# Forty-eight products on zeroed memory ahead of the first level of a linear-attention and MLP kernel

## Chip, cores and metric

The kernel runs on one core of a Trainium2 chip. The metric is the device time of one execution in microseconds, as the median of the runs.

## What is computed

The reference chains three stages on float32 data. First a gated linear attention over 4 batches, 8 heads, 768 steps and head size 48; then a token mix of rank 32 with an up and a down product (384 to 1536 to 384); then a gated MLP with a normalised spatial product.

```python
# attention, per batch and head
for t in range(S):
    state = alpha[t][:, None] * state + outer(k[t], v[t])
    y[t] = q[t] @ state
# first MLP
u = x + (x^T @ U @ V)^T
x = u + relu(u @ w_ch1) @ w_ch2
# second MLP
h = relu(x @ w_in); u, v = halves(h)
v = (v - mean(v)) / sqrt(var(v) + 1e-6)
out = (u * (w_spatial @ v + b_spatial)) @ w_out
```

## The kernel before

The attention turns the recurrence into levels: within chunks of 128 steps, level n scores queries against keys in blocks of size 1, 1, 2, 4 and so on, and keys and queries are scaled by totals of the decays between levels. Each batch has two groups of four heads, g = 0 and 1. The six levels below `MASKED` each make one set of small products, `square_scores` (line 778), 32 columns against weights of 32 columns, 96 records in the trace. The two levels behind them use line 826 (32 columns) and line 838 (64 columns, 48 records), and then come transposes of keys (L853), key-value products (L866), the output products (L883 and L892), the token mix (L916) and the turned copies (L931).

Batches are staggered: while one batch goes through the first MLP on TensorE (up at L901 and L962, down at L989 to L991, three float32r products per tile pair, high and low halves), the attention of the next is woven in by a planner (`SLOTS`) at fixed points of the written order. Batch 0 has nothing to be woven into. Its levels come first, and there group 1 works in a space of its own, `side_space`, laid over memory and PSUM banks that later stages use: its score banks are `ZB[0]` to `ZB[2]`, the main space's are `SB[0]` to `SB[2]`.

The order at the start is written out by hand for each engine, and each engine takes it in order:

- SyncE issues loads: queries, decays, masks and keys of group 0, then queries, decays and keys of group 1, then weights, values and the rest. No load waits for TensorE there.
- TensorE waits for `zeroed_s` to be 4 and runs a loop over the six levels, each with `first_level` of group 0 and of group 1. A product waits for the group's keys (`ld_k`), the queries spread by ScalarE (`qd_ready`) and the keys scaled by VectorE (`k_ready`).
- VectorE clears the masked score tiles `Ad` and the end of a PSUM bank in each space (L1678 and L1679), makes the decay totals of group 0 (`totals`, L1384), and then in `first_level` takes the masked scores out of PSUM (`take`, L1397), scales keys (`scale_k`, L1377) and queries (L1454). Then it does the same for group 1, and then one level after another for both.
- ScalarE spreads the queries (`spread`, L1080): level 0 of group 0, level 1 of group 0 once level 0 has been scored, level 0 of group 1, the total copies into PSUM of both groups (`total_copies`, L1117; for group 1 they go into `ZB[0]` and `ZB[2]`), and so on.
- GpSimd clears `Qd`, `A` and `St` and scales queries from level 2 on (L670). The down weights' high part `w2h` ([128, 12, 384], float32r) is first written by GpSimd at L678, after 63 us, when the stage behind the levels has begun.

The first half of the memory of `w2h` is not used before that; its second half stages three pieces of the up weights (`early`), and `w2l`, the tile behind it, holds the side space's keys.

Of the kernel before, what the change touches and what calls it, by code (L numbers as in the profile page):

```python
# [7 lines left out]
F32 = mybir.dt.float32  # L8
# [5 lines left out]
P = 128  # L14
# [55 lines left out]
TILE = 384  # L70
# [161 lines left out]
def build(nc, q, k, al, v, u_w, v_w, w1, w2, win, wst, wout, bias, ident_d, mask_d, out):  # L232
# [3 lines left out]
    with ExitStack() as ctx:  # L236
# [3 lines left out]
        def place(name, shape, offset, dt=F32):  # L240

            t = nc.alloc_sbuf_tensor_at(name, shape, dt, offset=base + offset)
            return t, offset + -(-4 * int(np.prod(shape[1:])) // 32) * 32

        def ps(name):
            return ctx.enter_context(nc.psum_tensor(name, [P, 512], F32))

        def sem(name):
            return ctx.enter_context(nc.semaphore(name))
# [6 lines left out]
        V_in, _ = place("V_in", [RANK3, SEQ], o)  # L256
# [13 lines left out]
        early, _ = place("early", [P, STAGE * PIECE], o + 2 * 4 * DB * FF1 + 4 * STAGE * PIECE)  # L270
# [4 lines left out]
        w2h, o = place("w2h", [P, F1B, DM], o, F32R)  # L275
# [54 lines left out]
        x2, _ = place("x2", [P, DB, SEQ], at_xn)  # L330
        x2l, _ = place("x2l", [P, DB, SEQ], at_xn, F32R)
# [5 lines left out]
        winf, _ = place("winf", [P, DB, FF2], o)  # L337
        winl, o = place("winl", [P, DB, FF2], o, F32R)
        BF, _ = place("BF", [P, 7, HS, TH], o)
# [9 lines left out]
        AF, _ = place("AF", [P, 7, HS, HF], o)  # L349
        AL, o = place("AL2", [P, 7, HS, HF], o, F32R)  # L350
        gf, _ = place("gf", [P, FGB, SEQ], o)
        gl, o = place("gl", [P, FGB, SEQ], o, F32R)
        partial, _ = place("partial", [P, FGB, SEQ], o)
# [4 lines left out]
        wof, _ = place("wof", [P, FGB, DM], o)  # L358
# [14 lines left out]
        ZB = [ps(f"ZB{i}") for i in range(DB)]  # L373
# [77 lines left out]
        gl_done = sem("gl_done")  # L451

        passed = sem("passed")
        stored = [sem(f"stored{i}") for i in range(2)]


# [15 lines left out]
        def read(eng, plan, j, b, e=None):  # L472

            e = e or plan.groups[j][3][-1]
            eng.wait_ge(two_read[e], plan.count(e) * b + plan.count(e, j))

        def space(a, g):
            return side_space if isinstance(a, int) and a == 0 and g == 1 else main_space
# [32 lines left out]
        def psum_total(w, L):  # L511

            if L == 2:

                return w.PB[0:ROWS, 0:FLAT // (2 * L)]
            bank, first = (w.SB[0], 0) if L == 4 else (w.SB[2], 0 if L == 8 else FLAT // 8)
            return bank[0:ROWS, first:first + FLAT // L]
# [139 lines left out]
        def _(pool):  # L657
# [15 lines left out]
            def split(n):  # L673

                where, loaded, value = slot(n)
                pool.wait_ge(loaded, value)
                _, hi, lo = WEIGHTS1[n]
                nc.gpsimd.tensor_copy(hi, where).then_inc(w2_hi, 1)  # L678
                pool.wait_ge(w2_hi, n - W1_PIECES + 1)
                nc.gpsimd.tensor_tensor(lo, where, hi.bitcast(F32), ALU.subtract).then_inc(w2_lo, 1)  # L680

            def split_low(n):


                pool.wait_ge(w_hi, n + 1 - STAGE)
                _, hi, lo = WEIGHTS1[n]
                nc.gpsimd.tensor_tensor(lo, slot(n)[0], hi.bitcast(F32), ALU.subtract).then_inc(w2_lo, 1)
# [34 lines left out]
            def gate_low(b):  # L722
                for n, (_, f0, h) in enumerate(GATED):
                    for f in range(f0, f0 + FP):
                        pool.wait_ge(gh_done, NHALF * FGB * b + FP * n + f - f0 + 1)
                        t = slice(h * TH, (h + 1) * TH)
                        nc.gpsimd.tensor_tensor(gl[:, f, t], gf[:, f, t], gh[:, f, t].bitcast(F32), ALU.subtract  # L727
                                                ).then_inc(gl_done, 1)
# [44 lines left out]
        def _(pe):  # L773
# [123 lines left out]
            def split_product(dst, weights, moving, pairs, total):  # L897

                for n, (w, m) in enumerate(pairs):
                    for x, y in ((0, 0), (1, 0), (0, 1)):  # L900
                        last = nc.tensor.matmul(dst, weights(x, w), moving(y, m), start=(n == 0 and x == y == 0),  # L901
                                                stop=(n == total - 1 and y == 1))
                return last
# [72 lines left out]
            def down(b, f):  # L976
# [5 lines left out]
                for d in range(DB):  # L982
# [7 lines left out]
                    nc.tensor.matmul(bank, w2l[:, i, cols], hi, start=False, stop=False)  # L990
                    nc.tensor.matmul(bank, w2h[:, i, cols], lo, start=False, stop=(i == F1B - 1)).then_inc(z_done, 1)  # L991

            def two_group(b, j, first):
                stage, i, h, _, _, at = TWO.groups[j]
                bank = TB[at]
                th = slice(h * TH, (h + 1) * TH)
                last_use, wrapped = TWO.last_use(j)
                if not wrapped:
                    read(pe, TWO, last_use, b)
                elif not first:  # L1000

                    read(pe, TWO, last_use, b - 1)
                else:

                    pe.wait_ge(h_lo, NF * BATCH)
                    if bank in ZB:
                        pe.wait_ge(z_read, NU * (BATCH - 1) + NU - DB + ZB.index(bank) + 1)
                if stage == "v":
                    pe.wait_ge(win_lo, DB)

                    pe.wait_ge(x2_lo, DB * (b + 1))
                    last = split_product(bank[:, 0:FG],
                                         lambda x, d: (x2h, x2l)[x][:, d, i * P:(i + 1) * P],
                                         lambda y, d: (winh, winl)[y][:, d, FG:FF2], [(d, d) for d in range(DB)], DB)
                elif stage == "g":
                    last = split_product(bank[:, 0:TH],
                                         lambda x, d: (winh, winl)[x][:, d, i * P:(i + 1) * P],
                                         lambda y, d: (x2h, x2l)[y][:, d, th], [(d, d) for d in range(DB)], DB)
                elif stage == "s":
                    k = SEVEN.index(i)  # L1020
                    fp = slice(h * P, (h + 1) * P)
                    pe.wait_ge(b_lo, SPLIT_B.index(k) + 1)
                    pe.wait_ge(ah_done, 7 * b + k + 1)
                    for m in range(HS):
                        for y, w in enumerate((BH[k][:, m, :], BL[:, k, m, :])):
                            nc.tensor.matmul(bank[:, 0:TH], AH[:, k, m, fp], w, start=(i in OPENS and m == y == 0),  # L1026
                                             stop=False, skip_group_check=True)
                    pe.wait_ge(al_done, 7 * b + k + 1)
                    for m in range(HS):
                        last = nc.tensor.matmul(bank[:, 0:TH], AL[:, k, m, fp], BH[k][:, m, :],  # L1030
                                                start=False, stop=(m == HS - 1), skip_group_check=True)
                else:
                    pe.wait_ge(wo_lo, 1)
                    rows = slice(i * P, (i + 1) * P)
                    gates = NHALF * FGB * b + (NHALF * FGB if i < HS else 3 * FP)
                    pe.wait_ge(gh_done, gates)
                    for f in range(FGB):
                        for w in (woh, wol):
                            nc.tensor.matmul(bank[:, 0:DM], gh[:, f, rows], w[:, f, :], start=(f == 0 and w is woh),  # L1039
                                             stop=False, skip_group_check=True)  # L1040

                    pe.wait_ge(gl_done, gates)
                    for f in range(FGB):
                        last = nc.tensor.matmul(bank[:, 0:DM], gl[:, f, rows], woh[:, f, :], start=False,
                                                stop=(f == FGB - 1), skip_group_check=True)
                last.then_inc(two_done, 1)

            pe.wait_ge(zeroed_s, 4)
            with pe.Fori(0, MASKED) as n:
                for g in range(GROUPS):  # L1050
# [17 lines left out]
            for j in range(TWO.n):  # L1068
                two_group(0, j, True)
# [5 lines left out]
        def _(act):  # L1075
# [35 lines left out]
            def total_copies(g):  # L1111
                w = space(0, g)

                act.wait_ge(tot_ready[g], 4)
                act.wait_ge(zeroed_s, 4)
                for L in (4, 8, 16):
                    nc.scalar.copy(psum_total(w, L), w.tot[L]).then_inc(tot_psum[g], 1)  # L1117

# [241 lines left out]
        def _(dve):  # L1360
# [311 lines left out]
            def aggregate(b, i):  # L1672
                dve.wait_ge(stat_done, NT * b + i + 1)
                dve.sem_inc(passed, 1)
                nc.vector.bn_aggr(mv[:, i, :], stats[:, i, :]).then_inc(mv_done, 1)

            for w in (main_space, side_space):
                nc.vector.memset(w.Ad[:, :, :, :], 0.0).then_inc(zeroed_s, 1)  # L1678
                nc.vector.memset(w.KVB[:, UNITS * BLOCK:512], 0.0).then_inc(zeroed_s, 1)  # L1679
# [97 lines left out]
```

## Time and profile before

| | |
|---|---|
| median of 2 runs | 728.48 us (728.19 and 728.77) |
| span of the profiled execution, first to last instruction | 723.9 us |
| TensorE products busy | 697.6 us (96%) |
| VectorE, ScalarE, GpSimd busy | 394.7, 340.2, 213.5 us |
| granted TensorE clock, mean | 1.000 |

The span leaves out what lies around the first and the last instruction; the profiled execution is one of those that the runs stand for, and its own time is not listed beside them, so the difference of 4.3 to 4.9 us to the two runs is what can be said of it. Busy times are sums over the whole span and don't tell which engine is late in a given stage. PEclk is the clock that the records report as granted, in tenths of full speed in the page's slices and as a share in the windows.

### The profile page before, as it was taken

The page shows a single profiled execution, that of the slowest core. Times are in us where ns is not written, and L with a number is a line of the kernel's source. Part 1 is how long each engine was busy: PE and PEld are TensorE (multiplying, and loading weights), DVE is VectorE, ACT ScalarE, POOL GpSimd, SP SyncE. Part 2 cuts the span into 40 slices and gives each one's busy share as a digit, 9 for nine tenths or more (in the row PEclk, how much of TensorE's full clock was granted, in tenths as well). Part 3 has the DMA queues.
Part 4 walks back from the last instruction along what each step waited for, and adds up shares of the span by engine and source line. Part 5 has one row for each costly group of instructions (what it writes and reads, how often), then busy time and mean ns, then how long its engine had stood idle before and what let it go on. Part 6 is the DMA issues. An engine that isn't in the chain of part 4 may idle for free.

```text
span 723.9 us, 25699 instructions
## 1 busy us (share of the span) xinstructions
PE 697.6 (96%) x11336; PEld 661.9 (91%) x11336; DVE 394.7 (55%) x666; ACT 340.2 (47%) x575; POOL 213.5 (29%) x143
## 2 busy tenths in 40 slices
PE   2799999999999999999999999999999999999998
PEld 2688989899899999999999999999998998999998
DVE  6898766546645644755552415125834842871671
ACT  5987655463654454555453332335523432532422
POOL 6704660410540310350220331461360060043022
PEclk9999999999999999999999999999999999999999
DMA  8415410411301221401100341011110101101001
GB/s 359 170 48 182 150 46 4 152 49 37 122 11 39 86 79 39 156 3 47 36 3 3 116 139 64 32 44 56 65 45 23 66 23 43 65 0 65 0 0 65
DMA packets 16524, 49.48 MB, mean 68 GB/s; under 512 B 1616, under 2 KB 9552, under 8 KB 15920
## 3 DMA queue, kind: packets, MB, share of 16 engines
q1 hardware_dynamic: 16432, 48.09, 19.1%
q8 instruction: 77, 1.26, 0.7%
q14 instruction: 15, 0.12, 0.1%
HBM read 38.65 MB, written 9.44 MB: 66 GB/s over the span
## 4 chain that ended last, share of the span: by engine, by line
PE 90%; DVE 3%; ACT 1%; issue 1%; DVEq 0%
PE HB L901 25%; PE ZB L989 7%; PE ZB L991 7%; PE ZB L990 7%; PE SB L901 6%; PE SB L1026 5%; PE SB L778 4%; PE ZB L901 4%; PE SB L883 2%; PE SB L1030 2%; PE ZB L1039 2%; PE ZB L1026 2%; PE SB L892 2%; PE SB L1039 2%; PE SB L838 1%; DVE K L1377 1%
## 5 line engine op out<-in xcount | busy, mean ns | idle before, releaser
L1557 DVE SCALAR_TENSOR_TENSOR hid_lo<-HB,hid_hi 128x384 fp32r<-128x384 f32 x92 | 51.2, 557 | 138.3 <-ACT hid_hi L1233 137.8
L1233 ACT ACTIVATE hid_hi<-HB 128x384 fp32r<-128x384 f32 x92 | 45.3, 492 | 157.6 <-PE HB L901 157.4
L989 PE MATMUL ZB<-hid_hi,w2h 128*128 128x384 f32 x288 | 98.2, 341 | 0.0
L901 PE MATMUL HB<-uh,w1h 128*128 128x384 f32 x276 | 97.7, 354 | 0.2 <-DVE ul L1553 0.2
L991 PE MATMUL ZB<-hid_lo,w2h 128*128 128x384 f32 x288 | 96.5, 335 | 0.0
L990 PE MATMUL ZB<-hid_hi,w2l 128*128 128x384 f32 x288 | 96.3, 334 | 0.0
L901 PE MATMUL HB<-uh,w1l 128*128 128x384 f32 x276 | 92.5, 335 | 0.2 <-issue 0.2
L901 PE MATMUL HB<-ul,w1h 128*128 128x384 f32 x276 | 92.5, 335 | 0.0
L1080 ACT COPY Qd<-Q 48x768 f32<-48x768 f32 x84 | 73.2, 871 | 14.2 <-POOL Q L670 5.2
L727 POOL TENSOR_TENSOR gl<-gf,gh 128x384 fp32r<-128x384 f32 x32 | 33.6, 1048 | 144.1 <-ACT gh L1273 143.8
L670 POOL TENSOR_TENSOR Q<-Q,bk 112x768 f32<-112x768 f32 x14 | 25.5, 1824 | 162.9 <-ACT Qd L1080 162.9
L778 PEld LDWEIGHTS SB<-Qd,K 112*32 112x32 f32 x4032 | 42.0, 116 | 22.6 <-issue 17.2
L670 POOL TENSOR_TENSOR Q<-Q,small 112x768 f32<-112x768 f32 x26 | 42.7, 1641 | 65.3 <-PE SB L826 31.2
L778 PE MATMUL SB<-Qd,K 112*32 112x32 f32 x4032 | 46.7, 205 | 13.3 <-DMA K<-in_k 9.3
L1377 DVE TENSOR_TENSOR K<-K,small 112x768 f32<-112x768 f32 x26 | 48.8, 1877 | 16.8 <-PE SB L838 9.5
L989 PEld LDWEIGHTS ZB<-hid_hi,w2h 128*128 128x128 f32 x288 | 54.0, 188 | 0.9
L1649 DVE BATCH_NORM_STATS2 stats<-vf 128x6 f32<-128x512 f32 x24 | 16.5, 692 | 69.8 <-ACT vf L1277 69.8
L901 PEld LDWEIGHTS HB<-uh,w1h 128*128 128x128 f32 x276 | 51.7, 187 | 2.9 <-DVE ul L1553 0.3
L990 PEld LDWEIGHTS ZB<-hid_hi,w2l 128*128 128x128 f32 x288 | 54.1, 188 | 0.0
L991 PEld LDWEIGHTS ZB<-hid_lo,w2h 128*128 128x128 f32 x288 | 54.1, 188 | 0.0
L901 PEld LDWEIGHTS HB<-uh,w1l 128*128 128x128 f32 x276 | 51.9, 188 | 0.5 <-issue 0.5
L901 PEld LDWEIGHTS HB<-ul,w1h 128*128 128x128 f32 x276 | 51.8, 188 | 0.0
(269 smaller groups left out, 1519.4 us busy)
## 6 DMA issues: line engine op xcount, KB each, us to landing
Q<-in_q SPq DMA_DIRECT2D x8, 768.0 KB, 5.8
AL<-in_al SPq DMA_DIRECT2D x7, 768.0 KB, 4.6
K<-in_k SPq DMA_DIRECT2D x7, 768.0 KB, 4.4
Vt<-in_v SPq DMA_DIRECT2D x8, 576.0 KB, 3.8
mid<-x2s SPq DMA_DIRECT2D x8, 576.0 KB, 3.5
x<-mid SPq DMA_DIRECT2D x4, 1152.0 KB, 5.2
out<-o_sb SPq DMA_DIRECT2D x24, 192.0 KB, 1.8
x2s<-in_w SPq DMA_DIRECT2D x9, 384.0 KB, 4.3
```

Of the source, the lines that this page charges most:

```text
L670: nc.gpsimd.tensor_tensor(qq, qq, t.broadcast_to([ROWS, FLAT // (2 * L), L]), ALU.mult).then_inc(q_ready[g], 1)
L727: nc.gpsimd.tensor_tensor(gl[:, f, t], gf[:, f, t], gh[:, f, t].bitcast(F32), ALU.subtract).then_inc(gl_done, 1)
L778: last = nc.tensor.matmul(bank[j * BLOCK:(j + 1) * BLOCK, u * BLOCK:(u + 1) * BLOCK], keys[:, first_key:first_key + BLOCK], queries[:, u, ...
L901: last = nc.tensor.matmul(dst, weights(x, w), moving(y, m), start=(n == 0 and x == y == 0), stop=(n == total - 1 and y == 1))
L989: nc.tensor.matmul(bank, w2h[:, i, cols], hi, start=(i == 0), stop=False)
L990: nc.tensor.matmul(bank, w2l[:, i, cols], hi, start=False, stop=False)
L991: nc.tensor.matmul(bank, w2h[:, i, cols], lo, start=False, stop=(i == F1B - 1)).then_inc(z_done, 1)
L1026: nc.tensor.matmul(bank[:, 0:TH], AH[:, k, m, fp], w, start=(i in OPENS and m == y == 0), stop=False, skip_group_check=True)
L1080: nc.scalar.copy(space(a, g).Qd[0 if first else n % 2][r, :, hh, :].rearrange("p u (n l) -> p u n l", l=block_size(n)), targets(Q[g][r, :] ...
L1233: nc.scalar.activation(hid_hi[:, i % HID, :], up_bank(i)[:, 0:TILE], ACT.Relu).then_inc(h_hi, 1)
L1377: nc.vector.tensor_tensor(kk, kk, t.broadcast_to([ROWS, FLAT // (2 * L), L]), ALU.mult).then_inc(k_ready[g], 1)
L1557: nc.vector.scalar_tensor_tensor(hid_lo[:, i % HID, :], up_bank(i)[:, 0:TILE], 0.0, hid_hi[:, i % HID, :].bitcast(F32), ALU.max, ALU.subtr ...
```

## The change

48 products are put in front of TensorE's wait for `zeroed_s`. They read the first two of the twelve rows of `w2h`, both as weights and as the moving operand, and write `ZB[0]`, `ZB[1]` and `ZB[2]`, with results that nobody reads. VectorE clears that memory as its first instruction. ScalarE waits for the last of them before the total copies of group 1.

```diff
+        spare_zeroed = sem("spare_zeroed")
+        spare_done = sem("spare_done")
...
+            def spare(bank, rows, m, n):
+
+                w = w2h[rows, 0, 0:m]
+                x = w2h[rows, 0:2, :].rearrange("p a b -> p (a b)")[:, P:P + n]
+                return nc.tensor.matmul(bank[0:m, 0:n], w, x, start=True, stop=True)
+
+            def spare_products():
+
+                every, halves = slice(0, P), (slice(0, P // 2), slice(P // 2, P))
+                pe.wait_ge(spare_zeroed, 1)
+                for _ in range(12):
+                    spare(ZB[0], every, P, 512)
+                for _ in range(6):
+                    spare(ZB[0], every, P, TILE)
+                for _ in range(4):
+                    for rows, bank in zip(halves, (ZB[1], ZB[2])):
+                        spare(bank, rows, P, TILE)
+                for _ in range(6):
+                    spare(ZB[0], halves[0], P, TILE)
+                for _ in range(6):
+                    spare(ZB[0], every, 96, TILE)
+                for _ in range(5):
+                    spare(ZB[0], every, P, 256)
+                for _ in range(5):
+                    last = spare(ZB[0], every, P, P)
+                last.then_inc(spare_done, 1)
...
+            spare_products()
             pe.wait_ge(zeroed_s, 4)
...
                 act.wait_ge(zeroed_s, 4)
+                if g:
+                    act.wait_ge(spare_done, 1)
                 for L in (4, 8, 16):
...
+            nc.vector.memset(w2h[:, 0:2, :].bitcast(F32), 0.0).then_inc(spare_zeroed, 1)
             for w in (main_space, side_space):
                 nc.vector.memset(w.Ad[:, :, :, :], 0.0).then_inc(zeroed_s, 1)
```

`P` is 128 and `TILE` is 384.

## Rows read from the trace of the kernel before

**Rows 1.** The page: busy time, granted clock by slice, and the chain by engine

```profile
PE 697.6 (96%) x11336; PEld 661.9 (91%) x11336; DVE 394.7 (55%) x666; ACT 340.2 (47%) x575; POOL 213.5 (29%) x143
...
PEclk9999999999999999999999999999999999999999
...
PE 90%; DVE 3%; ACT 1%; issue 1%; DVEq 0%
```

**Rows 2.** Windows: start:end, length, busy (records) by engine, PEclk, DMA share, GB/s

```profile
0.00:46.00 46.00, 26.81 (x1443) 24.88 (x1444) 36.44 (x54) 34.33 (x50) 24.27 (x19) 1.00 0.54 209
...
20.00:40.00 20.00, 15.49 (x992) 14.15 (x986) 17.30 (x23) 17.23 (x24) 13.19 (x8) 1.00 0.33 118
...
400.00:700.00 300.00, 299.67 (x1706) 290.10 (x1705) 147.77 (x256) 110.29 (x192) 84.42 (x55) 1.00 0.15 51
```

**Rows 3.** Timeline, 0 to 30 us: start, length, engine, line, operation, tiles, [idle before]

```profile
0.98 0.70 DVE L1678 MEMSET Ad<- 128x768 f32 x1 [0.98 <-PEq L1770]
...
7.10 0.96 DVE L1384 TENSOR_TENSOR bk<-AL 112x768 f32<-112x768 f32 x1 [4.19 <-DMA AL<-in_al]
...
9.28 1.51 PE L778 MATMUL SB<-Qd,K 112*32 112x32 f32 x96 [9.28 <-DMA K<-in_k]
...
10.85 1.78 ACT L1080 COPY Qd<-Q 48x768 f32<-48x768 f32 x2 [3.87 <-PE SB L778]
11.07 1.01 DVE L1397 COPY_PREDICATED Ad<-masks,SB 128x384 f32<-128x384 uint32 x1 [0.32 <-PE SB L778]
...
15.00 1.51 PE L778 MATMUL ZB<-Qd_side,K_side 112*32 112x32 f32 x96 [4.21 <-DMA K_side<-in_k]
...
16.12 0.48 ACT L1117 COPY ZB<-bk_side 112x384 f32<-112x384 f32 x1 [0.72 <-DVE small_side L1384]
...
16.88 1.03 DVE L1397 COPY_PREDICATED Ad_side<-masks,ZB 128x384 f32<-128x384 uint32 x1
...
21.76 1.05 DVE L1397 COPY_PREDICATED Ad_side<-masks,ZB 128x384 f32<-128x384 uint32 x1 [0.29 <-DVEq L1491]
...
23.26 1.06 DVE L1397 COPY_PREDICATED Ad<-masks,SB 128x384 f32<-128x384 uint32 x1 [0.45 <-PE SB L778]
...
28.23 0.95 DVE L1377 TENSOR_TENSOR K<-K,SB 112x768 f32<-112x768 f32 x1 [0.19 <-issue]
```

**Rows 4.** Lines 778 and 838: durations min/median/max in ns, first and last start

```profile
L778 PE MATMUL SB<-Qd,K x576: 241/241/263, 9.3 to 34.2; 112*32 112x32 f32 x192
...
L778 PE MATMUL SB<-Qd,K x1152: 189/230/263, 9.3 to 89.2; 112*32 112x32 f32 x192
...
L838 PE MATMUL ZB<-Q,K_side x48: 218/311/311, 42.9 to 45.4; 48*64 48x64 f32 x48
```

**Rows 5.** Timeline of TensorE: the same two shapes, early and late

```profile
40.33 2.82 PE L838 MATMUL SB<-Q,K 48*64 48x64 f32 x48
...
84.99 1.03 PE L778 MATMUL SB<-Qd,K 112*32 112x32 f32 x96
...
97.78 1.61 PE L838 MATMUL SB<-Q,K 48*64 48x64 f32 x48
```

**Rows 6.** Timeline of TensorE, dense products and half-width ones; the page's weight loads

```profile
50.95 1.13 PE L883 MATMUL ZB<-Vt,A_side 128*64 128x48 f32 x32
...
55.75 2.47 PE L892 MATMUL SB<-St,Q 112*128 112x96 f32 x20
...
73.38 0.33 PE L990 MATMUL ZB<-hid_hi,w2l 128*128 128x384 f32 x1
73.55 0.33 PE L991 MATMUL ZB<-hid_lo,w2h 128*128 128x384 f32 x1
...
L990 PEld LDWEIGHTS ZB<-hid_hi,w2l 128*128 128x128 f32 x288 | 54.1, 188 | 0.0
```

**Rows 7.** The chain of waits at 39 us and VectorE's timeline at 40.56 us

```profile
39.06 0.58 issue
...
40.56 0.96 DVE L1377 TENSOR_TENSOR K_side<-K_side,small_side 112x768 f32<-112x768 f32 x1 [0.65 <-PE ZB L826]
```

## Prediction

> **What bounds the kernel now.** I read the page first, then the timeline of the first 46 us, then the same shapes of product early and late, then the chain of waits around 36 to 45 us. The busy table [rows 1] shows TensorE busy for 697.6 of 723.9 us, and 90% of the chain that ended last is TensorE's. So over the kernel as a whole TensorE is the bound, and whatever delays the point at which its dense part begins is paid in full at the end. The change touches only the stretch in front of that part. There TensorE is busy for 26.81 of 46 us [rows 2], against 299.67 of 300 us late in the kernel, so in the first 46 us something else is late.
>
> The timeline [rows 3] says what. TensorE sits idle until 9.28 us, when the keys have landed; its first product of 96 records ends 10.79 (9.28 + 1.51). VectorE has then been waiting 0.32 us for it (its masked copy begins at 11.07) and ScalarE 3.87 us (its query spread begins at 10.85). From there VectorE has no gap until 21.76, each instruction following the one before; ScalarE's only idle stretches in it are one of 0.72 us at 16.12, where it waits for totals that VectorE makes, and none of note after that until 29.24. So the first product of level 0 is the starting gun of two engines that are full behind it, in a fixed order. A later first product moves all of it.
>
> The second thing to see is TensorE's rate. The granted clock reads 1.00 from the first slice to the last, the higher of its levels [rows 1, 2]; the durations of identical shapes do not agree with that. The 576 records of the main group's masked-level product between 9.3 and 34.2 us last 241 ns in the median and at the least, while on the same line, with the later ones included, the shortest lasts 189 [rows 4]. The 96-record product takes 1.51 us in every early pass and 1.03 us at 84.99; the 48-record product of 48x64 takes 2.82 us at 40.33 and 1.61 us at 97.78 [rows 5]. Per record the latter is (2.82 - 0.31)/47 = 53.4 ns against (1.61 - 0.22)/47 = 29.6 ns, a ratio of 1.80. The records of its second early pass run from 311 ns down to 218 [rows 4], so the rate rose at the very end of that pass, about 45.4 us, after some 5 us in which TensorE had no gap (40.33 to 45.4). From 45.7 on everything has its late duration. So the first 45 us run at the slow rate, in spite of the column, and I go by the durations. The Trainium skill (TensorE: Matmul & The Clock Gate, section Part 1: The HAM clock gate) says an idle array runs at 1.2 GHz and sustained matmul activity lifts it to 2.4 GHz; by that rule, the ratio of 1.80 agrees, and the granted clock column doesn't.
>
> **The change part by part.** *Memset of w2h.* VectorE clears 128x768 elements ahead of its four memsets. The same size takes 0.70 us [rows 3]. VectorE then idles 4.19 us until 7.10 for the decays, so its 0.73 us (start to start) are hidden by a DMA wait; the other memsets end at 3.65 instead of 2.92, and their users start after 9 us. Without that wait it would cost 0.73. The two rows of w2h that it clears are first written for real by GpSimd, behind the level stage. Cost: 0.
>
> *The ScalarE wait on spare_done.* It stands before the side space's total copies, at 16.12 us today. The spare products precede level 0 in TensorE's own queue and ScalarE's own spread for level 1 of the first group, which it runs earlier in its order, waits for the end of that level 0; so the wait is met whenever it is reached. Behind it are queued the query spreads, but it never ends last. Cost: 0.
>
> *The spare products.* They number 12 of 512 columns, 6 of 384, 4 pairs of 384 on half the rows each, 6 of 384 on half rows, 6 of 384 with 96 outputs, 5 of 256, 5 of 128: 48 instructions, 6144 + 2304 + 3072 + 2304 + 2304 + 1280 + 640 = 18,048 columns. They start when the memset is done, 0.98 + 0.70 = 1.68, say 1.75 us. Their price at the fast rate comes from the dense stretch: starts of 128x384 products of the same type lie 173 ns apart ((74.59 - 73.38)/7; the first two of those eight stand in [rows 6]), 0.451 ns a column. Slow is 1.80 times that, 0.81 ns. All fast, they take 8.1 us; all slow, 14.7 us. The weight loads (188 ns busy each in the dense part, hidden there) I take as hidden. The pairs may run side by side: records with 64-wide weights, in turn on two halves of the array, take (1.13 - 0.22)/31 = 29 ns for 48 columns, 0.61 ns a column, where full-width ones take (2.47 - 0.28)/19 = 115 ns for 96, 1.2 ns a column [rows 6]. I take that for the pairs too, which removes 1,536 columns, 0.7 us when fast. Its other bound is no saving.
>
> How long do they run slow? The nearest row is the dense run at 40.33, which turned after about 5 us, and that value I take. Bounds: at once (0 us) and never, as the level products between 16.85 and 36.3 never did. With 5.0 us slow, 5.0/0.00081 = 6,170 columns are done; 18,048 - 6,170 - 1,536 = 10,342 columns at 0.451 ns are 4.66 us. The run is 9.66 us long and ends at 1.75 + 9.66 = 11.4. All fast it would end at 9.2, all slow at 15.2 to 16.5.
>
> *What is late then.* Level 0 of the first group begins at 11.4 instead of 9.28 and, at the fast rate, takes 1.03: it ends 12.44 instead of 10.79, which is 1.65 us later. VectorE's masked copy at 11.07 and ScalarE's spread at 10.85 move by that. The side group's keys land at 15.0 and its product is wanted by VectorE at 16.88, so this one has room. The full order behind passes the 1.65 us on to 21.8 and, by the same chain, to 36 us.
>
> *What speed behind gives back.* Between 28 and 36 us VectorE is the bound: it scales keys for 0.95 us, its masked copy stands right behind, and its only gaps are the 0.19 that it has with its own last copy [rows 3], one per level and group. Faster products buy nothing there. Where VectorE does wait for TensorE is at 11.07 (0.32), at 23.26 (0.45) and at 40.56 (0.65) [rows 3, 7]. So a rate held high until 45 us gives back at most 0.45 + 0.65 = 1.1 us behind the first product (the 0.48 of that product is in the sum already). The big saving of 1.2 us per 48x64 product falls under VectorE's and ScalarE's copies, which fill 40.56 to 45.7. I take none of it: the products of 16.85 to 36.3 were three quarters dense (15.49 of 20 us busy in 20 to 40 us [rows 2]) and ran slow to the end, and at the fast rate they would leave TensorE still more idle. The other bound is 1.1 us.
>
> **The sum** on the profiled execution: 723.9 + 0 + 0 + 1.65 - 0 = 725.55 us of span. The two timed runs lie 4.3 to 4.9 us above that span with a median of 728.48; the forecast is 728.48 + 1.65 = 730.1 us, slower by 0.2%. A measurement of this kernel can tell about 2% (14.6 us) from no change, so this is within no change.
>
> **The rivals.** *The rate stays high.* Same delay, but TensorE keeps the fast rate through the levels; the waits at 23.26 and 40.56 go. For it: a later batch's same small products run fast, though between dense ones. Against it: the slow rows to 36.3. Time: 730.1 - 1.1 = 729.0.
>
> *A small gain (the other side).* The turn comes early enough for the spares to end by about 9.3 us, when the keys land. Level 0 then starts on time and ends at 10.31, VectorE's 0.32 wait is gone, and with the rate held so are 0.45 and 0.65: 1.42 us, 727.1. It decides at an end of the spares of 9.3, which needs a slow stretch near 0. In between, each microsecond of slow stretch costs 0.44 us (1 - 0.451/0.81), so a net gain exists up to a delay of 1.1, an end near 10.9, which is a slow stretch of about 3.8 us with the rate held.
>
> *The change does not do what it says.* The zeroed products never raise the rate. 14.7 us from 1.75 end at 16.5 and level 0 takes 1.51: it ends 18.0 instead of 10.79, 7.2 us late, 735.7 us; with pairs side by side 734.4. For it: 27 us of products without a turn. Against it: those were 32 columns on 32-wide weights, the spares are as wide as the dense ones. Even this is within 2%.
>
> The Trainium skill (TensorE: Matmul & The Clock Gate, section The mechanism under Part 3: Packing small matmuls) says that a weight load overlaps running products only when its row group differs. By it the 128-row spares would pay their loads in the open; the dense rows of that shape, with starts 173 ns apart beside weight loads of 188 ns [rows 6], do not agree.
>
> **How the numbers follow.** Forecast (delay, no gain behind): 0.45, own range 729.2 to 731.6. Rate held: 0.22. Small gain: 0.13, 726.9 to 728.2. Never turns: 0.13. Anything else, such as the 0.58 us issue gap at 39.06 [rows 7] moving with the longer TensorE program: 0.07. The range of 727.0 to 734.0 leaves out the case that never turns and about half of the last one. Faster by over 2% would need 14.6 us from a stretch in which at most 1.4 us wait for TensorE: 0.01. Slower by over 2% needs twice the worst price: 0.02. Within 2%: 0.97.
>
> **What would show it.** Right: spare records from about 1.7 us, 512-column ones first near 415 ns apart, then near 230; their end near 11.4; the first level product starting there and ending near 12.4; VectorE's first masked copy near 12.7; the dense part 1 to 2 us later than today. The level products either back at 241 ns (forecast) or at 189 (rate held). Wrong: spares that never come down from twice the fast spacing, an end before 10 us, a VectorE or ScalarE order that absorbs the delay before 36 us, or a difference born after 46 us, where I expect none.

## Result and the profile after

The changed kernel ran at 743.81 and 736.81 us, a median of 740.31 against 728.48 before; the ratio is 1.018, with a 95% interval of 1.0145 to 1.0214. In five rounds later (e1 below) the same kernel took 735.73 us against 727.34, a ratio of 1.0103 (1.0058 to 1.0148), with runs from 730.65 to 741.53. The forecast was 730.1 us in a range up to 734.0. The change costs some 7 to 12 us, not 1.65.

The page of the changed kernel, for its slower run (743.81 us), answers to [rows 1]:

```profile
span 741.5 us, 25796 instructions
...
PE 718.8 (97%) x11384; PEld 681.6 (92%) x11384; DVE 394.0 (53%) x667; ACT 340.1 (46%) x575; POOL 212.0 (29%) x143
...
PEclk9665999989999999999999999999999999999999
```

48 more products, 21 us more of busy TensorE. The granted clock now has slices below the highest in the first tenth of the span, and a lower one once more near 150 us. The timeline of TensorE for the first 64 us answers to [rows 3 and 5] (start, length, engine, line, operation, idle before it and what ended that; line numbers have grown by 2 up to the spare products: 778 is now 780, 883 is 885):

```profile
1.74 10.82 PE L999 MATMUL ZB<-w2h 128*128 128x512 f32 x48 [1.74 <-DVE w2h L1709]
12.49 1.03 PE L780 MATMUL SB<-Qd,K 112*32 112x32 f32 x96
17.31 1.84 PE L780 MATMUL ZB<-Qd_side,K_side 112*32 112x32 f32 x96 [3.79 <-ACT Qd_side L1110]
...
39.06 1.50 PE L828 MATMUL SB<-Q,K 48*32 48x32 f32 x96 [0.32 <-DVE K L1409]
...
48.01 2.12 PE L855 MATMUL SB<-ident,K 112*128 112x112 f32 x10
...
55.42 1.10 PE L885 MATMUL SB<-Vt,A 128*64 128x48 f32 x32
58.59 1.85 PE L885 MATMUL ZB<-Vt,A_side 128*64 128x48 f32 x31 [2.07 <-issue]
```

The spare products start as forecast, at 1.74 us, and end about 1.1 us later than forecast; level 0 is fast as forecast and runs from 12.49 to 13.52 us instead of 11.4 to 12.4. The changed kernel is late by 3.2 us at the start of level 0, 2.6 us at line 828 (39.06 against 36.42) and 2.3 us at the transposes (48.01 against 45.74), which is the part that the forecast dealt with. The rest comes behind it. At 56.52 TensorE has 2.07 us in which it waits for nothing that the profile shows ("issue"). The old kernel ran through these products with no gap. Then it goes on at the low rate (1.85 us where the product takes 1.10). The windows of the changed kernel, start:end, busy by engine, clock, DMA share and GB/s:

```profile
31.00:51.40 20.40, 18.18 (x724) 17.21 (x711) 18.23 (x26) 17.00 (x28) 6.79 (x5) 0.50 0.01 2
51.50:56.50 5.00, 5.00 (x179) 4.81 (x178) 4.53 (x18) 4.83 (x8) 0.00 (x0) 1.00 0.58 161
...
58.60:75.00 16.40, 16.40 (x185) 15.86 (x185) 6.90 (x13) 4.58 (x10) 7.80 (x6) 0.50 0.44 145
75.50:100.00 24.50, 24.06 (x588) 21.89 (x587) 16.98 (x28) 17.56 (x29) 9.59 (x5) 1.00 0.42 141
```

Two stretches at 0.50, that is at 1.2 GHz. The old kernel left the slow one at 45.4 us and, by its records, had no second until its end. The first dense product stands at 81.50 us against 68.68, 12.8 us late. The chain of the changed kernel further on (start, length, what):

```profile
105.28 1.51 issue
...
147.23 0.57 issue
147.80 1.00 PE SB L780 x63
148.80 2.08 issue
```

Not all of this is one thing, though the profile calls all of it "issue": the 1.51 us in front of line 828 end 0.10 us after VectorE has scaled the keys that this product reads (102.93 + 3.77 = 106.70), and the 0.57 us stand in the kernel before too, as 0.59 at 133.57. Behind the 2.08 us the clock is at 0.50 once more until 157 us. The span is 17.6 us longer: 2.3 of it by the transposes, 10.5 more by the first dense product (1.3 in front of the gap at 56.52, 2.2 with it, and 7.0 in the slow stretch behind it), 0.7 more by 106.8 us, and some 4 between there and the end.

### The profile page after: what moved, and what is told of

It reads as the page before. It is cut to its first block, busy times and chain, and to the rows that moved or that the text cites. A ratio compares the mean times of both kernels' runs of the same rounds, so it can differ in the third digit from the quotient of the medians.

```text
span 741.5 us, 25796 instructions
## 1 busy us (share of the span) xinstructions
PE 718.8 (97%) x11384; PEld 681.6 (92%) x11384; DVE 394.0 (53%) x667; ACT 340.1 (46%) x575; POOL 212.0 (29%) x143
## 3 DMA queue, kind: packets, MB, share of 16 engines
q8 instruction: 77, 1.26, 0.7%
## 4 chain that ended last, share of the span: by engine, by line
PE 91%; DVE 3%; issue 1%; ACT 1%; DVEq 0%
PE HB L903 25%; PE ZB L991 7%; PE ZB L993 7%; PE ZB L992 7%; PE SB L903 6%; PE SB L1055 4%; PE SB L780 4%; PE ZB L903 4%; PE SB L885 2%; PE SB L1059 2%; PE ZB L1068 2%; PE ZB L1055 2%; PE SB L894 2%; PE SB L840 2%; PE SB L1068 1%
## 5 line engine op out<-in xcount | busy, mean ns | idle before, releaser
L1265 ACT ACTIVATE hid_hi<-HB 128x384 fp32r<-128x384 f32 x92 | 45.3, 492 | 164.0 <-PE HB L903 163.9
L672 POOL TENSOR_TENSOR Q<-Q,small 112x768 f32<-112x768 f32 x26 | 40.9, 1572 | 73.4 <-PE SB L828 32.4
L1409 DVE TENSOR_TENSOR K<-K,small 112x768 f32<-112x768 f32 x26 | 48.8, 1875 | 16.7 <-PE SB L840 9.6
L1429 DVE COPY_PREDICATED Ad<-masks,SB 128x384 f32<-128x384 uint32 x42 | 33.9, 807 | 36.3 <-PE SB L780 33.1
```

What stands on the lines that cost most here:

```text
L672: nc.gpsimd.tensor_tensor(qq, qq, t.broadcast_to([ROWS, FLAT // (2 * L), L]), ALU.mult).then_inc(q_ready[g], 1)
L1265: nc.scalar.activation(hid_hi[:, i % HID, :], up_bank(i)[:, 0:TILE], ACT.Relu).then_inc(h_hi, 1)
L1409: nc.vector.tensor_tensor(kk, kk, t.broadcast_to([ROWS, FLAT // (2 * L), L]), ALU.mult).then_inc(k_ready[g], 1)
L1429: nc.vector.copy_predicated(dst, m, src).then_inc(a_dve[g], 1)
```

## Experiments

All were run with five rounds against the kernel before. Beside each stands the length of TensorE's built program relative to before: it was 1,270,656 bytes then and 1,276,800 with the change. The page's section on queues counts the loads of this program:

```profile
q8 instruction: 77, 1.26, 0.7%
```

77 packets and 1.26 MB make 16 KB for one load. The queue is TensorE's: its program is 1.27 MB long, and with two loads more in e9 and e10 the count is 79. (The short programs of the other engines are 0.12 MB in another queue.)

Before the runs, one reading that all of them need. "Issue" in a chain only says that the profile names no releaser. Two kinds of such gaps matter here.

The first kind stands inside a run of like products, or between two of them, and ends 1.2 to 1.6 us after a packet of the instruction queue. I call it a dry gap: TensorE has used up its program and waits for the next 16 KB. The packets' times are in the traces. In all 20 of them, 37 gaps of over 0.5 us stand between two products of the same line and tile, and all 37 end 1.2 to 1.6 us after such a packet. Six dry gaps as examples:

| run | TensorE stops | packet, start to end | goes on | after the packet |
|---|---|---|---|---|
| before | 39.06 | 37.42 to 38.40 | 39.65 | 1.25 |
| changed | 56.52 | 56.35 to 57.31 | 58.59 | 1.28 |
| changed | 148.80 | 148.62 to 149.58 | 150.88 | 1.30 |
| e1 | 80.16 | 79.48 to 80.42 | 81.77 | 1.35 |
| e4 | 81.39 | 82.10 to 82.98 | 84.44 | 1.46 |
| e9 | 21.08 | 23.54 to 24.60 | 25.89 | 1.29 |

Short products use up 16 KB fast: at 128 bytes each (48 of them made 6,144 bytes) 16 KB hold 128, and 96 of line 778 take 1.03 us at the high rate, so by estimate 16 KB last 1.4 us. Dense ones, 173 ns apart, take 22 us for them.

The second kind stands in front of a level's first product and ends 0.10 us after VectorE's scaling of the keys (L1409), so it is a wait for VectorE. The scaling lasts 0.95 us in the first 46 us, but 5.38 us in e1 at 93.73, beside GpSimd's work:

```profile
93.11 1.53 POOL L672 TENSOR_TENSOR Q<-Q,small 112x768 f32<-112x768 f32 x1 [1.95 <-ACT Qd L1110]
...
93.73 5.38 DVE L1409 TENSOR_TENSOR K<-K,small 112x768 f32<-112x768 f32 x1
...
96.36 1.94 POOL L697 TENSOR_TENSOR x2s<-uh,ul 128x384 f32<-128x384 f32 x2
```

GpSimd has hardly a break from 93.11 to 98.30, and the scaling ends 0.81 us behind that, at 99.11. Two others in e1 (83.27 + 3.20 and 88.21 + 3.76) end 0.81 and 0.80 us behind a GpSimd instruction of line 689, and the longest of the kernel before (89.99 + 3.17) ends 0.81 us behind one of line 695. So these scalings seem held up by GpSimd; no run here isolates that.

**e1, the change again.**

> The changed kernel unchanged, in five rounds, to see its spread: its first two runs lie 7 us apart (743.81 and 736.81). Theory F (the 48 instructions move the places at which TensorE's program runs dry; each dry gap near 2 us long lets the clock fall for several us): the gaps of about 2 us come back in the same place of the program, and the time stays 8 to 15 us above the kernel before. Theory P (the clock's falls come by the phase at which a run meets the level stage): the gaps may be absent while the time is still high, and the runs differ by 5 us and more.

735.73 us, ratio 1.0103. The profiled run (span 735.9) is 12.0 us longer than that of before and it is a cleaner case than the first: there is no slow stretch behind the levels, and line 933 begins 3.5 us late (65.04 against 61.58). Between 79 and 100 us its chain has these pieces:

```profile
80.16 1.61 issue
...
85.60 0.97 issue
...
90.94 1.14 issue
...
94.86 4.35 issue
```

8.1 us in 19 us. Only the first, 1.61, is a dry gap, after 60 of the 96 products of line 780. The other three, 6.5 us together, are waits for VectorE's scaling; at the same levels the kernel before waits 0.50 us in all. They follow from the first: it delays VectorE's masked copy to 82.43, and so the scaling comes at 83.27, when GpSimd is at work (82.20 to 85.66), where in the kernel before it came at 78.49, in front of GpSimd's next instruction, and took 1.00 us. By line 828 of the next batch (105.57 against 93.26) the run is 12.3 us late, and no more is added. So P fails as the sole cause. F has its dry gaps, one of them in the place of the first run's (1.33 us at 54.94), but it says nothing of the waits that they set off, which are the larger part here. The runs differ by 11 us.

**e2, the products as loops.** (+3,392 bytes)

```diff
-                for _ in range(12):
+                with pe.Fori(0, 12) as _:
                     spare(ZB[0], every, P, 512)
```

and so for each shape, the last product peeled.

> The same 48 products with the same work for TensorE, written as loops, so that TensorE's program grows by far fewer instructions (9 products instead of 48). Theory F: the late gaps of 2 us go or move, and without a fall of the clock behind 52 us the time is 1 to 5 us above the kernel before. Theory P: the products raise the clock at about 7 us as before, it falls in the level stage as before, and the time is 8 to 15 us above.

742.10 us, 1.0197 (1.0173 to 1.0222). It did not separate the theories, since the loops are slow: the same 48 products take from 1.80 to 18.7 us, and level 0 is 9.4 us late.

```profile
1.80 16.92 PE L999 MATMUL ZB<-w2h 128*128 128x512 f32 x48 [1.80 <-DVE w2h L1710]
```

**e3, 48 tiny products.** (+6,144 bytes, as the change)

```diff
-                for _ in range(12):
-                    spare(ZB[0], every, P, 512)
...
+                for _ in range(48):
+                    last = spare(ZB[0], slice(0, 32), 32, 2)
```

> 48 products again, each of 2 columns on 32 rows and 32 outputs: the program grows by the same number of instructions, but they take under 4 us, end well before the keys land at 9.3 us and are too small to raise the clock. Theory F: the gaps of 2 us stay and the time is 6 to 12 us above the kernel before. Theory P and the plain delay theory D (the first level product is late by 3.2 us and nothing else matters): no difference, within 1 us.

736.37 us, 1.0091 (1.0058 to 1.0123), as much as the change itself. These products are done at 4.5 us, level 0 starts at 9.43, and the clock does not rise before 51 us. Nothing in them is late or wide, and the loss is there:

```profile
9.43 1.51 PE L780 MATMUL SB<-Qd,K 112*32 112x32 f32 x96 [4.98 <-DMA K<-in_k]
...
56.84 1.08 PE L885 MATMUL ZB<-Vt,A_side 128*64 128x48 f32 x31 [1.07 <-issue]
```

The gap before the fourth product of line 885 stands in the same place of the program as in the changed kernel (2.07 us) and in e1 (1.33 us). D and P fail as explanations of the whole: 48 instructions that do nothing cost what 48 wide ones cost.

**e4, only the 12 widest.** (+1,536 bytes)

> Only the 12 products of 512 columns: they end near 7 us, before the keys land, so there is no delay, and the clock rises at about the same time. 36 fewer instructions than the change. Theory D: the whole loss goes, 0 to 1 us below the kernel before. Theory P: the clock still rises near 7 us and falls in the levels, 3 to 12 us above. Theory F: the places move by a quarter of what they moved, no firm number, a gap of 2 us or none.

732.16 us, 1.0060 (1.0037 to 1.0083). Level 0 starts at 9.38, on time, the clock rises at 6.1 us, and still 4.8 us are lost, with a dry gap of 3.06 us at 81.39 and a wait of 1.51 us for VectorE's scaling at 100.77. D fails again. This alone can't tell F from P.

**e5, the frame with one product; e6, 128 tiny products.** (+128 and +16,384 bytes)

```diff
-                for _ in range(48):
+                for _ in range(128):
                     last = spare(ZB[0], slice(0, 32), 32, 2)
```

> The frame of the change without its bulk: the memset, both semaphores, ScalarE's wait, and one product of 2 columns. Theory F (length of TensorE's program): 1 product instead of 48 leaves the dry gaps as in the kernel before, at most 0.6 us each up to 100 us, and the time within 1 us of it. Theory M (the memset or the semaphores are what costs, since the 48 tiny products cost 9 us with them): 5 to 9 us above the kernel before, as with 48.

728.34 us, 1.0009 (0.9994 to 1.0025). Memset, semaphores and wait cost nothing that can be told, so M fails.

> 128 tiny products. The instruction loads in the trace are of 16 KB; if a record of TensorE is one instruction of 64 bytes, a product with its weight load is 128 bytes and 128 of them are one whole load, where 48 are three eighths of one. They end near 9 us, when the keys land. Theory F with a fixed grid of 16 KB: the gaps return to where they were and the time to within 2 us of the kernel before. Theory F without a grid (any lengthening makes a later part dry): 5 to 12 us above, as with 48 or more.

728.93 us, 1.0016 (0.9999 to 1.0033). 80 tiny products more than e3, and 7 us less. Length as such is not what costs. Its largest issue gap on the chain behind 50 us is 0.60 us, and that one is a wait for VectorE. It has dry gaps as well, of 1.12 us in level 0 and 0.92 us at 40.14, where they cost little.

**e7, 12 wide and 116 tiny products.** (+16,384 bytes)

> 12 products of 512 columns, then 116 tiny ones: the clock is raised as in the change, TensorE is late for level 0 by 1 to 3 us, and the program grows by one whole load of 16 KB. Theory F with a grid: what is left is the delay and the falls of the clock in the levels, 2 to 5 us above the kernel before, with no gap of over 1 us before 100 us. Theory P (the raised clock and its falls carry the loss): 8 to 15 us above.

731.96 us, 1.0065 (1.0047 to 1.0082), inside what F foresaw in number, but with a gap that it did not foresee: three records of level 0 come 3.14 us after the others.

```profile
9.75 1.00 PE L780 MATMUL SB<-Qd,K 112*32 112x32 f32 x93
13.88 0.32 PE L780 MATMUL SB<-Qd,K 112*32 112x32 f32 x3 [3.14 <-issue]
```

e6 has its dry gap of 1.12 us at the same record. The difference is when the load came: its packet starts at 9.51 us in e6 and at 11.58 in e7. The DMA engines are full there (a share of 1.02 from 5 to 20 us in e7); that the data hold the load up is argued, not shown. Behind 50 us no gap is over 0.6.

**e8, the late start alone.** (+64 bytes)

```diff
             pe.wait_ge(zeroed_s, 4)
+            pe.wait_ge(zeroed_a[1], 2)
```

> The kernel before with one added wait: TensorE's first level waits for GpSimd's last memset, which ended 11.63 us there, so level 0 starts about 2.4 us later with no spare product and one instruction more. Theory D: 2.0 to 3.0 us above the kernel before, no more. Theory P (a shift against the clock's own rhythm decides by itself whether the clock rises late): 2 to 8 us, with runs far apart.

729.99 us, 1.0033 (1.0017 to 1.0049), 2.7 us above the kernel before. Level 0 starts at 12.17, which is 2.89 us late.

```profile
12.17 1.51 PE L778 MATMUL SB<-Qd,K 112*32 112x32 f32 x96 [12.17 <-POOL St_side L737]
```

A late level 0 is thus passed on nearly in full, as the prediction had it (2.7 of 2.9 us by the medians, 2.4 by the ratio), and it is worth some 2.5 of the 8 us.

**e9 and e10, level 0 in front of the loop.** (+32,960 bytes, two loads and 192 bytes) e9 has all 48 products, e10 one.

```diff
             pe.wait_ge(zeroed_s, 4)
-            with pe.Fori(0, MASKED) as n:
+            first_level(0, 0)
+            for _ in range(16):
+                pad = spare(ZB[0], slice(0, 32), 32, 2)
+            pad.then_inc(spare_done, 1)
+            first_level(1, 0)
+            with pe.Fori(1, MASKED) as n:
```

(63 pads in e10.)

> All 48 products of the change, but TensorE's program grows by two loads of 16 KB and 192 bytes instead of 6,144 bytes: level 0 of both groups stands in front of the loop instead of inside it, and 16 tiny products stand between the two groups, where TensorE waits for the second group's keys. Theory F with a grid: no gap of over 1.3 us behind 50 us and a time 3 to 6 us above the kernel before (the late start, and the clock of the stages up to 60 us). Theory P (spare products on the clock are what costs): 8 to 13 us, as the change.

> The same program length as e9 with one tiny product in front and 63 between the groups, so no wide product and no late level 0. It is the control of e9. Theory F with a grid: 0 to 2 us above the kernel before. If standing in front of the loop costs by itself, or a load of the program has to come in beside the data in the first 20 us, 3 us and more.

734.30 us, 1.0089, and 731.62 us, 1.0058. e10 misses F's number (0 to 2 us) upward; e9, 7.4 us up by the medians and 6.5 by the ratio, misses it (3 to 6) too. The cause is in both timelines: four records at the end of a level product come 4.23 us late in e10 and 4.80 us in e9, both before 26 us; e9 has a dry gap of 0.61 us at 18.43 and one of 2.04 us at 95.96 as well.

```profile
17.33 1.49 PE L780 MATMUL SB<-Qd,K 112*32 112x32 f32 x92
23.05 0.32 PE L780 MATMUL SB<-Qd,K 112*32 112x32 f32 x4 [4.23 <-issue]
```

These kernels were meant to stand at a harmless place and moved two loads into the stretch in which data fills the queues. What they do show: at equal length the wide products, whose level 0 starts 3.7 us later (12.83 against 9.16), cost 734.30 - 731.62 = 2.7 us, about what e8's late start did.

**e11 and e12, increments instead of products.** (+6,144 and +22,528 bytes)

```diff
             pe.wait_ge(zeroed_s, 4)
+            for _ in range(96):
+                pe.sem_inc(passed, 1)
```

(352 in e12.)

> The kernel before with 96 semaphore increments of 64 bytes ahead of the first level, no product, no memset and no new semaphore: TensorE's program is longer by the same 6,144 bytes as in the change, and TensorE is idle there anyway. Theory F: 6 to 10 us above the kernel before, with gaps of 1 to 3 us behind 50 us. Theory T (tiny products disturb by what they do on the array or in PSUM): within 1 us of the kernel before.

> 352 increments, 22,528 bytes: one load of 16 KB more than e11 and so the same place on a grid of 16 KB. If they run at under 25 ns each they end before the keys land. Theory F with a grid: as e11, 6 to 10 us above. Without a grid (more length is worse, and the good result with 128 tiny products was luck): clearly different from e11, by 4 us or more.

737.70 us, 1.0150, and 784.92 us, 1.0739. Increments proved far slower than thought: level 0 starts at 18.02 and 57.39 us, so one takes (57.39 - 18.02)/256 = 154 ns. The times are spoilt by that and e12's number decides nothing for or against a grid. Its chain says more, between 126 and 148 us, beside the one of e1 shown above:

```profile
127.18 1.64 issue
...
132.65 0.98 issue
...
137.97 1.14 issue
...
141.89 4.36 issue
```

Four gaps of 1.64, 0.98, 1.14 and 4.36 us against 1.61, 0.97, 1.14 and 4.35, at the same places of the program, 47.0 us later each time. The two programs are longer by 6,144 bytes and by 6,144 bytes and one load; one starts with wide products and a raised clock, the other with increments and no product at all. What they share is the place of every instruction on a grid of 16 KB. The first gap is the dry one, again after 60 products and 1.32 us after its packet; the other three are the waits for VectorE that it sets off. e11, on the same grid too, has its dry gap in the same place (1.27 us after 60 products) and then waits of 1.31, 0.79 and 4.70. So the grid fixes where a dry gap stands; its size and what it sets off vary.

**e13 to e16, four more lengths.** (+2,048, +8,192, +12,288 and +14,336 bytes; 16, 64, 96 and 112 tiny products)

> 16 tiny products, 2,048 bytes, one eighth of a load. Theory F with a grid: the dry gaps are other ones than in e3 and e5, in place and size, and the loss lies anywhere from 0 to 10 us but its gaps explain it to 2 us. The 12 wide products (1,536 bytes) that lay close to this place lost 4.8 us; the same place should lose 3 to 6 without them.

> 64 tiny products, 8,192 bytes, half a load. Theory F with a grid: near the 48 (6,144 bytes), 4 to 10 us above. If more length alone were worse: above e3's 9 us and below nothing.

> 96 tiny products, 12,288 bytes, three quarters. Theory F with a grid: the gaps again in other places; by length alone it should lose more than 9 us, by the grid it may lose anything from 0 to 8.

> 112 tiny products, 14,336 bytes, seven eighths. Theory F with a grid: near the 128, 0 to 4 us above the kernel before. By length alone: 9 us or more.

With e3, e5 and e6 they are one series, in which only the number of tiny products differs:

| tiny products | bytes | ratio to before | 95% interval |
|---|---|---|---|
| 1 | 128 | 1.0009 | 0.9994 to 1.0025 |
| 16 | 2,048 | 1.0073 | 1.0047 to 1.0099 |
| 48 | 6,144 | 1.0091 | 1.0058 to 1.0123 |
| 64 | 8,192 | 1.0112 | 1.0081 to 1.0144 |
| 96 | 12,288 | 1.0072 | 1.0048 to 1.0096 |
| 112 | 14,336 | 0.9997 | 0.9987 to 1.0008 |
| 128 | 16,384 | 1.0016 | 0.9999 to 1.0033 |

At most 0.2% at the ends, 5 to 8 us in the middle. By length alone 112 would have to be worse than 96. The numbers expected for e13, e14 and e16 held, and e15 lies in F's wide range of 0 to 8 us; whether the gaps of e13 explain its loss to 2 us can't be said, since its profiled run (729.29 us) lost only 1.8.

The timelines show the grid itself. In the second set of line 828 (826 in the kernel before) TensorE runs dry after 57 products in the kernel before, 56 with one tiny product in front, 45 with the 12 wide ones of e4, 41 with 16, and, one load further on, after 89 with 96, 73 with 112 and 57 again with 128. Here are e13 and e16:

```profile
39.78 0.77 PE L828 MATMUL ZB<-Q,K_side 48*32 48x32 f32 x41 [0.18 <-issue]
42.00 0.97 PE L828 MATMUL ZB<-Q,K_side 48*32 48x32 f32 x55 [1.46 <-issue]
...
38.95 1.19 PE L828 MATMUL ZB<-Q,K_side 48*32 48x32 f32 x73 [0.15 <-issue]
41.23 0.54 PE L828 MATMUL ZB<-Q,K_side 48*32 48x32 f32 x23 [1.09 <-issue]
```

Each 128 bytes in front move the gap by one product, and 16 KB put it back. The next batch's level near 80 us does the same: dry after 96 products with 12 in front, 60 with 48 (e1 and e3), 44 with 64, 12 with 96. The place decides the price: in e5 a dry gap of 1.31 us after 56 products of line 828 costs nothing that can be told, while VectorE and ScalarE set the pace there; near 80 us TensorE is the bound.

Profiles of single runs don't carry the whole series: the profiled run of e14 (729.20 us) was its fastest, 4.8 us below its median.

**e17 and e18, wide products at the harmless place.** (+14,336 bytes) 12 wide and 100 tiny; all 48 of the change and 64 tiny behind them.

> 12 wide products and 100 tiny ones, 14,336 bytes as in e16, done near 9 us. Theory F: no delay and no dry gap beyond e16's, so what is left is what the raised clock does: between 1.5 us below e16 (if the clock helps in the levels) and 1 us above it. Theory P (the wide products bring the clock into a rhythm that costs): 3 us and more above e16.

> All 48 products of the change and 64 tiny ones behind them, 14,336 bytes. Level 0 begins near 14 to 15 us, 5 us late. Theory F plus D: 5 to 7 us above e16, all of it there before 30 us, and no gap of 2 us behind 50 us. Theory P: 8 us and more above e16.

729.14 us, 1.0022 (1.0005 to 1.0039), and 730.94 us, 1.0052 (1.0032 to 1.0071). e18 is the change plus 64 useless products. It runs 3.3 us above the kernel before, where the change alone, in its own five rounds, ran 8.4 above. Level 0 starts later than in e1 (13.50 against 11.58) and the sum is still better. P's 8 us are not there, and F's 5 to 7 us above e16 were a little too many. Against e16's ratio of 0.9997 the difference is 0.0055, or 4.0 us, for 4.0 us of late level 0 (13.50 against 9.49), and 0.0025, or 1.8 us, for e17, whose level 0 is 0.65 us later (10.14). F had allowed e17 1 us above e16 at most. So a raised clock gives nothing back here and may cost 1 us in e17.

```profile
13.50 1.03 PE L780 MATMUL SB<-Qd,K 112*32 112x32 f32 x96
...
30.30 1.51 PE L780 MATMUL SB<-Qd,K 112*32 112x32 f32 x96 [0.35 <-DVE K L1398]
```

(The first line is e18's, the second e17's, back at the slow duration.) No version beats the kernel before: e16 equals it.

## Why the prediction was wrong

The step that failed is the last of its cases: *anything else, such as the 0.58 us issue gap at 39.06 moving with the longer TensorE program*, to which it gave 0.07 and no price. This was the main term; with it failed the expectation of no difference behind 46 us. The prediction counted the 48 instructions as work for the array and not as 6,144 bytes of program in front of everything else. The runs show that these bytes alone, without wide products and without a late start, cost 6.6 to 9.0 us (e3), and that 14,336 or 16,384 bytes cost 0 to 1.7 (e16, e6). TensorE's program comes in loads of 16 KB, and where short float32 products cross the foot of a load TensorE can run dry, for 0.6 to 4.8 us in these traces. In the dense part such a gap delays the chain by its length, and it can set off more: waits for VectorE's scaling (6.5 us in e1) and a slow stretch of the clock (7.0 us in the first profiled run). The kernel before had a dry gap too, the 0.58 us of [rows 7], in a place where it was harmless. The Trainium skill (Runtime: NRT & Kernel Launch, section Instruction fetch mechanics) says that programs are refilled in blocks of 16 KiB and that crossing a boundary is mostly hidden. The size agrees with 1.26 MB in 77 packets; the hiding doesn't hold in these stretches, with dry gaps of 1.61 (e1), 3.06 (e4) and 4.80 us (e9).

Point by point:

- *Memset and ScalarE's wait at nothing*: right (e5).
- *The spares slow for 5.0 us, ending at 11.4*: nearly. The clock of the changed kernel rose at 7.1 us, 5.3 us after their start, but level 0 could follow only at 12.49. The pairs did run side by side (each pair's two starts are 3 ns apart). Among what the sum priced too low are the changes of rows (0.26 to 0.28 us from start to start instead of 0.17) and the last products of 128 columns (0.11 us instead of 0.06). In e1, where the rate rose at 5.1 us, level 0 starts at 11.58.
- *The delay of level 0 is passed on in full*: right in kind. Level 0 ends 2.73 us late with the change (13.52 against 10.79), VectorE's first masked copy starts 2.71 us late (13.78 against 11.07), and e8 measures 2.7 us for 2.9. The term is mis-sized, 1.65 forecast.
- *The clock falls back in the levels, nothing is given back*: right. The slow duration is there from 31 us on in the changed kernel. What the forecast missed is that the slow stretch then lasts longer, to 51.4 instead of 45.4 us, over products that are on the chain: ten transposes of line 855 take 2.12 us instead of 1.18. This, too, occurs without wide products, in e8 (to 53.0 us) and in e3 (to 51.4), so it belongs to coming late or to a run's own chance and not to the spares.
- *No difference born behind 46 us*: wrong, by 15 us in the first profiled run (17.6 less the 2.3 at the transposes) and by 10.6 in that of e1 (12.0 less 1.4).
- *The never-turning and the small-gain rivals*: neither came.

In the first profiled run two slow stretches, 58.6 to 75 us and 150 to 157 us, come with the gaps of 2.07 and 2.08 us. In e4 one comes with the dry gap of 3.06 us (84.6 to 88.0 us), in e3 one with a dry gap of 1.48 us (143.6 to 146.8 us), and in e1 one with the wait of 4.35 us; none comes with e1's dry gaps of 1.33 and 1.61. That idle time of TensorE, dry or not, lets the clock fall is what these rows suggest; I did not isolate it. Nor is it settled why runs of one kernel with the same program differ by 5 to 11 us (e1: 730.65 to 741.53) where those of e16 lie within 1.6; that the size of a dry gap depends on how loads and data meet is only argued.

As shares of the loss of e1 (8.4 us by the medians, 7.5 by the ratio): about 3 for the late start (e8, e18) and the rest, 5, for the place of the program, that is for dry gaps and what they set off. e3 lost 9.0 by the medians and 6.6 by the ratio without any late start, so the two don't simply add.

## What to carry to other kernels

An instruction costs its place in the program as well as its time: when a change adds or removes instructions on an engine that runs thousands of short ones, compare it with a version padded to the same length by something idle, and try a few lengths before the difference is put down to what the instructions do. Warming up an engine pays only if the stretch behind it waits for that engine; here VectorE and ScalarE set the pace, and the rate was lost again before the dense part. Before an "issue" gap is put down to the program, look at what ended just before the engine went on: three of e1's four were waits for VectorE. And read a rate from the durations of equal shapes, since the clock column of the kernel before showed 1.00 over 45 us at half rate.

## What was not expected of the hardware

- A semaphore increment on TensorE takes 154 ns (e11, e12), against 57 ns for a tiny product with its weight load (the 48 of e3 take 2.72 us).
- Loops of one product stretch 48 products from 10.8 to 16.9 us (e2).
- TensorE goes on 1.2 to 1.6 us after the end of the packet that brings its program, in all 37 dry gaps of over 0.5 us inside a run of like products. A level's products can be cut by such a gap of 3.1 to 4.8 us in the first 26 us, when the DMA engines are full or nearly so (e7, e9, e10).
- A scaling of keys on VectorE that takes 0.95 us alone takes up to 5.4 us while GpSimd works, and ends 0.8 us behind it (e1).
- Products on zeroed memory raise the clock: 5.3 us after their start in the changed kernel, 3.3 us in e1.
- The granted clock is recorded only from its first transition on: the record of the kernel before begins at 45.3 us, and those of e13 and e14 are empty (a mean of 1.00, no row on the page), so only durations tell the slow stretch.
